# Transposing the remainder columns of the probabilities unsplit, two tiles at a time, and splitting them when they leave PSUM

### What is the reference?

```python
# q, k, v: (4, 8, 576, 64) f32; x: (2304, 512)
scores = 0.125 * q @ k.T                       # per head, 576 x 576
scores = where(scores >= max(scores) - tau, scores, -1e9)
attn = exp(scores - max); attn /= sum(attn) + 1e-9
x = (attn @ v), heads side by side
h = ((x @ w1) * (x @ w2)) @ w3 @ w_out         # first dense layer, 512 -> 1024 -> 512
h = h @ w_in;  g = h * sigmoid(h)              # second, 512 -> 2048 -> 512
out = g @ w_out2
```

### What does the change do?

GpSimd no longer splits the remainder columns. It normalises them from `prob` straight into `p_rem`, now 64 plain fp32 columns for each tile, and then the other 512 columns in place. The job "rem" transposes two tiles at once, as one block of 128 columns, so that it has two transposes in place of four; the even tiles land on partitions 0 to 63 and the odd ones on 64 to 127. ACT writes their high parts in two casts of 64 x 256, DVE then writes the low parts in two subtractions of 64 x 256, and now DVE releases the bank. The fifth tile's remainder is handled in the same way in `tr_ps`: the ACT cast covers 64 partitions and DVE gets a subtraction of 64 x 64.

```diff
--- before.py
+++ after.py
@@ -177,7 +177,7 @@
     v_raw, _ = place("v_raw", [P, NT, D], F32)
     qk_nat, _ = place("qk_nat", [P, 2, NT, 2 * D], F32R)
     qk_raw = qk_nat[:, :, :, :].bitcast(F32)
-    p_rem, _ = place("p_rem", [P, NT, 2 * REM], F32R)
+    p_rem, _ = place("p_rem", [P, NT, REM], F32)
     pv_tmp, _ = place("pv_tmp", [P, 2, HALF], F32)
     uo_hi, e = place("uo_hi", [P, 7, 2, NH], F32R, D0)
     uo_raw, _ = place("uo_raw", [P, 7, 2, NH], F32, e)
@@ -205,7 +205,7 @@
     v_hi_made, v_lo_made = sem("v_hi_made"), sem("v_lo_made")
     scores_ready, max_ready, thr_ready = sem("scores_ready"), sem("max_ready"), sem("thr_ready")
     exp_ready, masked, den_ready, inv_ready = sem("exp_ready"), sem("masked"), sem("den_ready"), sem("inv_ready")
-    normed, rem_hi_made, rem_lo_made = sem("normed"), sem("rem_hi_made"), sem("rem_lo_made")
+    normed, rem_hi_made = sem("normed"), sem("rem_hi_made")
     transposed, pt_hi_made, pt_lo_made = sem("transposed"), sem("pt_hi_made"), sem("pt_lo_made")
     pt_rem_made = sem("pt_rem_made")
     job_ready = [sem("job_ready0"), sem("job_ready1")]
@@ -601,12 +601,11 @@
         m, tile = rows(s), b * SLOTS + s
         pe.wait_ge(ident_made, 2)
         pe.wait_ge(normed, tile + 1)
-        pe.wait_ge(rem_lo_made, tile + 1)
         since(pe, pt_lo_made, tile - 1)
         for kt in range(FULL):
             last = nc.tensor.transpose(tr_ps[:, s % 2, kt * m:(kt + 1) * m], prob[0:m, s % 4, kt * P:(kt + 1) * P], ident[0:m, 0:m])
         if t == FULL:
-            last = nc.tensor.transpose(tr_ps[:, s % 2, FULL * m:FULL * m + m], p_rem[0:m, t, :].bitcast(F32), ident[0:m, 0:m])
+            last = nc.tensor.transpose(tr_ps[0:REM, s % 2, FULL * m:FULL * m + m], p_rem[0:m, t, :], ident[0:m, 0:m])
         last.then_inc(transposed, 1)
 
     def pe_job(pe, b, job):
@@ -626,9 +625,9 @@
                 last = nc.tensor.transpose(acc[:, n * P:(n + 1) * P], qk_nat[:, n, FULL, :].bitcast(F32), ident[:, :])
         elif kind == "rem":
 
-            pe.wait_ge(rem_lo_made, b * SLOTS + i * NT + FULL)
-            for t in range(FULL):
-                last = nc.tensor.transpose(acc[:, t * P:(t + 1) * P], p_rem[:, t, :].bitcast(F32), ident[:, :])
+            pe.wait_ge(normed, b * SLOTS + i * NT + FULL)
+            for n in range(FULL // 2):
+                last = nc.tensor.transpose(acc[:, n * P:(n + 1) * P], p_rem[:, 2 * n:2 * n + 2, :].rearrange("p t n -> p (t n)"), ident[:, :])
         elif kind == "pv":
 
 
@@ -814,13 +813,21 @@
                 wait_job(act, b, ("pv", h - 1, e))
         act.wait_ge(transposed, b * SLOTS + s + 1)
         if t == FULL:
-            nc.scalar.copy(pt_hi[:, FULL, FULL * P:S], tr_ps[:, s % 2, FULL * m:(FULL + 1) * m]).then_inc(pt_rem_made, 1)
+            nc.scalar.copy(pt_hi[0:REM, FULL, FULL * P:S], tr_ps[0:REM, s % 2, FULL * m:(FULL + 1) * m]).then_inc(pt_rem_made, 1)
         nc.scalar.copy(pt_hi[:, 0:FULL, t * P:t * P + m],
                        tr_ps[:, s % 2, 0:FULL * m].rearrange("p (a n) -> p a n", a=FULL)).then_inc(pt_hi_made, 1)
 
     def act_ab_hi(act, batch, half, m):
         wait_read(act, batch + 1, ("b", half, m))
         nc.scalar.copy(ab_hi[:, m, :], ab_f[:, m % 2, :]).then_inc(ab_hi_made, 1)
+
+    def rem_of(half, odd):
+
+        cols = pt_hi[half * REM:(half + 1) * REM, FULL, 0:FULL * P].rearrange("p (a b n) -> p a b n", a=2, b=2)
+        return cols[:, :, odd, :]
+
+    def rem_in(acc, odd):
+        return acc[odd * REM:(odd + 1) * REM, 0:2 * P].rearrange("p (a n) -> p a n", a=2)
 
     def act_job(act, b, job):
         bank, n = job_turn(b, job)
@@ -848,7 +855,8 @@
 
             nc.scalar.copy(pv_tmp[to, m, :], acc[of, 0:HALF]).then_inc(tmp_made, 1)
         elif kind == "rem":
-            nc.scalar.copy(pt_hi[:, FULL, 0:FULL * P], acc[:, :]).then_inc(bank_free[bank], 1)
+            nc.scalar.copy(rem_of(0, 0), rem_in(acc, 0))
+            nc.scalar.copy(rem_of(1, 1), rem_in(acc, 1)).then_inc(rem_hi_made, 1)
         elif kind == "a":
 
             nc.scalar.copy(a_sb[:, m % 2, :], acc[:, 0:HALF]).then_inc(bank_free[bank], 1)
@@ -1084,6 +1092,9 @@
         h, t = divmod(s, NT)
         m = rows(s)
         dve.wait_ge(pt_hi_made, b * SLOTS + s + 1)
+        if t == FULL:
+            nc.vector.tensor_tensor(pt_hi[REM:P, FULL, FULL * P:S], tr_ps[0:REM, s % 2, FULL * m:(FULL + 1) * m],
+                                    pt_hi[0:REM, FULL, FULL * P:S].bitcast(F32), ALU.subtract)
         nc.vector.tensor_tensor(pt_lo[:, :, t * P:t * P + m], tr_ps[:, s % 2, 0:FULL * m].rearrange("p (a n) -> p a n", a=FULL),
                                 pt_hi[:, 0:FULL, t * P:t * P + m].bitcast(F32), ALU.subtract).then_inc(pt_lo_made, 1)
 
@@ -1098,6 +1109,10 @@
             since(dve, x_lo_made[m], b * KX + i // 2 - (KX - 1))
             nc.vector.tensor_tensor(x_f[of, i // 2, m * HALF:(m + 1) * HALF], acc[of, 0:HALF], pv_tmp[of, m, :],
                                     ALU.add).then_inc(bank_free[bank], 1)
+        elif kind == "rem":
+            dve.wait_ge(rem_hi_made, b * H + i + 1)
+            nc.vector.tensor_tensor(rem_of(1, 0), rem_in(acc, 0), rem_of(0, 0).bitcast(F32), ALU.subtract)
+            nc.vector.tensor_tensor(rem_of(0, 1), rem_in(acc, 1), rem_of(1, 1).bitcast(F32), ALU.subtract).then_inc(bank_free[bank], 1)
         elif kind == "b":
             tile = ((b - 1) * 2 + i) * KF + m
             abank, an = job_turn(b, ("a", i, m))
@@ -1299,17 +1314,13 @@
 
         m, tile = rows(s), b * SLOTS + s
         wait_aside(pool, (consts_made, 5), (inv_ready, tile + 1))
-        p = prob[0:m, s % 4, :]
-        nc.gpsimd.tensor_scalar(p, p, row_inv[0:m, s % 2:s % 2 + 1], p_add[0:m, :], ALU.mult, ALU.add).then_inc(normed, 1)
-
-        pool.wait_ge(normed, tile + 1)
+        inv = row_inv[0:m, s % 2:s % 2 + 1]
         if s % NT == 0 and tile > 0:
             wait_job(pool, *((b, ("rem", s // NT - 1)) if s > 0 else (b - 1, ("rem", H - 1))))
         since(pool, transposed, tile - NT + 1)
-        nc.gpsimd.tensor_scalar(p_rem[0:m, s % NT, 0:REM], p[:, FULL * P:S], 1.0, 1.0, ALU.mult, ALU.mult).then_inc(rem_hi_made, 1)
-        pool.wait_ge(rem_hi_made, tile + 1)
-        nc.gpsimd.tensor_tensor(p_rem[0:m, s % NT, REM:2 * REM], p[:, FULL * P:S], p_rem[0:m, s % NT, 0:REM].bitcast(F32),
-                                ALU.subtract).then_inc(rem_lo_made, 1)
+        nc.gpsimd.tensor_scalar(p_rem[0:m, s % NT, :], prob[0:m, s % 4, FULL * P:S], inv, p_add[0:m, :], ALU.mult, ALU.add)
+        p = prob[0:m, s % 4, 0:FULL * P]
+        nc.gpsimd.tensor_scalar(p, p, inv, p_add[0:m, :], ALU.mult, ALU.add).then_inc(normed, 1)
 
     def pool_ab_lo(pool, batch, half, m):
         pool.wait_ge(ab_hi_made, (batch * 2 + half) * KF + m + 1)
```

### Where does the old version spend its time?

How to read it: one execution, slowest core, us unless ns; L and a number is a source line. 1 busy time by engine, 2 the same in 40 slices (tenths; PEclk the granted TensorE clock), 3 DMA queues, 4 the chain that set the end, 5 groups by cost and what they waited for, 6 DMA issues and landing times.

```text
span 1075.8 us, 20729 instructions
## 1 busy us (share of the span) xinstructions
PE 1036.8 (96%) x6960; PEld 980.8 (91%) x6960; DVE 700.1 (65%) x1622; ACT 598.4 (56%) x1213; POOL 574.0 (53%) x844
## 2 busy tenths in 40 slices
PE   5888889999999999999999999999999999999998
PEld 4878788999999999999999999999998999889997
DVE  6777777777767777777777542546658665775542
ACT  6566666766666666667666433343455445554432
POOL 6566667756657657657566421234445443444342
PEclk9999999999999999999999999999999999999999
DMA  6324231212212131211211021242213512231201
GB/s 185 96 75 127 80 76 40 50 50 49 47 52 57 30 80 29 62 47 37 61 43 45 23 80 37 75 149 79 66 52 100 175 46 72 79 126 51 80 20 58
DMA packets 112007, 74.97 MB, mean 70 GB/s; under 512 B 64544, under 2 KB 96288, under 8 KB 111904
## 3 DMA queue, kind: packets, MB, share of 16 engines
q1 hardware_dynamic: 111904, 73.66, 24.7%
HBM read 55.05 MB, written 9.44 MB: 60 GB/s over the span
## 4 chain that ended last, share of the span: by engine, by line
PE 86%; DVE 6%; issue 3%; ACT 3%; POOL 1%; DMA 0%; SPq 0%; DVEq 0%; ACTq 0%; POOLq 0%
PE acc_ps L664 19%; PE tr_ps L731 15%; PE sc_ps L758 11%; PE acc_ps L676 9%; PE acc_ps L646 6%; PE sc_ps L593 6%; PE acc_ps L758 5%; PE tr_ps L607 5%; PE acc_ps L696 4%; PE acc_ps L622 3%; DVE prob L1066 1%; DVE neg_max L1052 1%; DVE uo_lo L1189 1%; PE acc_ps L631 1%; PE acc_ps L648 1%
## 5 line engine op out<-in xcount | busy, mean ns | idle before, releaser
L1303 POOL TENSOR_SCALAR prob<-prob,row_inv,p_add 128x576 f32<-128x576 f32 (+1 forms) x160 | 133.4, 834 | 130.6 <-DVE row_inv L1081 130.6
L1362 POOL TENSOR_TENSOR g_lo<-gate,g_hi 128x384 fp32r<-128x384 f32 x96 | 103.3, 1086 | 106.1 <-ACT g_hi L964 106.1
L664 PE MATMUL acc_ps<-x_hi,w_hi 128*128 128x288 f32 x512 | 156.2, 305 | 3.2 <-POOL x_lo L1349 3.2
L664 PE MATMUL acc_ps<-x_lo,w_hi 128*128 128x288 f32 x512 | 150.9, 295 | 0.0
L664 PE MATMUL acc_ps<-x_hi,w_lo 128*128 128x288 f32 x512 | 150.9, 295 | 0.0
L1066 DVE SCALAR_TENSOR_TENSOR prob<-sc_ps,thresh,prob 128x576 f32<-128x576 f32 (+1 forms) x160 | 129.4, 808 | 19.8 <-ACT prob L806 19.7
L958 ACT ACTIVATE gate<-h_sb 128x384 f32<-128x384 f32 x96 | 50.5, 526 | 163.1 <-DVE h_sb L1203 163.1
L1052 DVE TENSOR_REDUCE neg_max<-sc_ps 128x1 f32<-128x576 f32 (+1 forms) x160 | 119.9, 749 | 21.8 <-PE sc_ps L593 21.8
L1203 DVE TENSOR_TENSOR h_sb<-tr_ps,part_sb 128x384 f32<-128x384 f32 x96 | 53.2, 554 | 120.9 <-PE tr_ps L731 120.8
L818 ACT CAST pt_hi<-tr_ps 128x512 fp32r<-128x512 f32 (+1 forms) x160 | 87.4, 546 | 69.4 <-PE tr_ps L607 68.4
L806 ACT ACTIVATE prob<-sc_ps,neg_max 128x576 f32<-128x576 f32 (+1 forms) x160 | 119.2, 745 | 12.1 <-DVE neg_max L1052 10.3
(11 more groups left out here) (130 smaller groups left out, 2866.3 us busy)
## 6 DMA issues: line engine op xcount, KB each, us to landing
w_f<-in_moe_w_in_dram SPq DMA_DIRECT2D x48, 256.0 KB, 4.4
wo_f<-in_moe_w_out_dram SPq DMA_DIRECT2D x24, 512.0 KB, 3.7
k_st<-k_st SPq DMA_DIRECT2D x62, 144.0 KB, 2.5
u_dram<-u_sb SPq DMA_DIRECT2D x32, 144.0 KB, 1.7
out_dram<-o_sb SPq DMA_DIRECT2D x18, 256.0 KB, 2.4
qk_nat<-in_q_dram SPq DMA_DIRECT2D x32, 128.0 KB, 2.1
qk_nat<-in_k_dram SPq DMA_DIRECT2D x32, 128.0 KB, 2.4
v_raw<-in_v_dram SPq DMA_DIRECT2D x32, 128.0 KB, 2.2
```

Source lines behind the costliest of these rows:

```text
L664: last = nc.tensor.matmul(acc[:, 0:HALF], w[:, kt, m * P:(m + 1) * P], x[:, kt, cols], start=(kt == 0 and w is hi and x is x_hi), stop=(kt ...
L1303: nc.gpsimd.tensor_scalar(p, p, row_inv[0:m, s % 2:s % 2 + 1], p_add[0:m, :], ALU.mult, ALU.add).then_inc(normed, 1)
L1362: nc.gpsimd.tensor_tensor(g_lo[g % 2][:, quarter, :], gate[:, quarter, :], g_hi[g % 2][:, quarter, :].bitcast(F32), ALU.subtract).then_inc ...
```

### How long did it take before?

| | before |
|---|---|
| time, median of 3 | 1077.49 us (1077.14 to 1077.5) |
| the profiled execution's own time | 1077.63 us |
| its span | 1075.8 us |
| busy, share of the span | PE 96%, PEld 91%, DVE 65%, ACT 56%, POOL 53% |
| TensorE clock granted, mean | 0.995 |

### What was expected?

The prediction took TensorE to bound the kernel from 330 to 550 us, with waits in the first batch. It summed 1077.5 + 3.6 (24 heads) + 1.5 (first batch) to about 1082.5 us, range 1075 to 1088 us.

### What happened to the run time?

Change in run time: +1.6%.

The changed kernel took 1094.33 us, median of 4 runs (1093.82 to 1094.87), against 1077.49 us (1077.14 to 1078.03): 1.0156 times the time before, 95% interval 1.0138 to 1.0173, so 16.8 us slower. The profiled execution took 1094.24 us, its span is 1092.3 us.

A forecast was written before the change was run, and what follows sets the result against it.

The forecast's parts named there:

- the two costs that the sum rests on: Net loss from the longer bank hold, 3.6 us over 24 heads, and 1.5 us put on the first batch.
- TensorE bounds the kernel behind the first batch, and two transposes fewer give back 0.22 us a head: From 330 to 550 us PE is busy 219.34 of 220 us; the saving is 5.3 us in 24 heads.
- The release comes 1.5 us after the transposes, so TensorE stalls 0.3 to 0.4 us a head: At the "rem" job's bank: stall against 0.22 us saved, net loss about 0.15 us a head, 3.6 us over 24.
- The forecast's own four pieces: In the bank's hold: two ACT casts of about 0.37 us each, then two DVE subtractions of about 0.41 us each.
- The added VectorE work is otherwise off the path: Most added DVE work costs nothing, since DVE is busy 160.08 of 220 us from 330 to 550 us.
- The first batch costs 1.5 us: In the first batch PE gains little because it already waits, and DVE and the bank come later: 1.5 us.
- The named way to the other side: Bank release within 1.13 us, keeping 5 to 6 us of PE saving: 1072 us; chance of faster by over 0.2%: 0.18.

### Why was the prediction wrong?

The forecast was slower, by 5 us, to 1082.5 us with a range of 1075 to 1088 us. The kernel became 16.8 us slower. The direction and the main mechanism held; the two costs that the sum rests on were too small, and one cost had no term. The step that failed is the length of the hold described next: 1.5 us in the forecast, 1.68 us measured, and in the first batch 1.5 us of cost against 6.7 us.

**The main cause** is that a bank of PSUM, where TensorE's results land, is held longer. TensorE's jobs share two banks, `acc_ps`, by turns. The remainder's transposes left in one ScalarE cast of 0.59 us, and the next piece in that bank loaded its weights 1.13 us after they ended. Now two casts and two VectorE subtractions stand before the release, one behind the other, and that piece loads its weights 1.73 us after they end. What this costs was measured on 22 steps, a step being the time from one head's remainder job to the next head's: they took 408.30 us before the change and 418.50 us after it. With ScalarE releasing the bank, and the same VectorE work left in place on operands outside it, they took 406.33 us, 12.2 us less than with the change, and the kernel 1082.24 us. With one cast taken out of the hold and all the work kept, the kernel took 1086.51 us and the 22 steps 8.2 us less, 0.37 us each. The forecast was 11.8 us short: 6.6 us behind the first batch (10.2 us in the 22 steps, where it had 3.6 us for 24 heads) and 5.2 us in the first batch. Step by step:

- *TensorE bounds the kernel behind the first batch, and two transposes fewer give back 0.22 us a head.* Right: their part of the chain went from 0.44 to 0.23 us, and the matmuls behind them start 0.22 us earlier within a head. With the hold taken away this saving appears as steps of 18.21 us in place of 18.39 us.
- *The release comes 1.5 us after the transposes, so TensorE stalls 0.3 to 0.4 us a head.* This is the step that failed. The release came 1.68 us after them, TensorE stalls 0.57 to 0.64 us, and the net loss is 0.37 to 0.44 us a head and not 0.15 us. The forecast's own four pieces add up to 1.56 us before any hand-over; it came to 1.5 us by allowing for overlap between neighbours on an engine, and there was none: the casts of 0.37 us start 0.38 us apart (458.60, 458.98), the subtractions of 0.42 us start 0.43 us apart (459.38, 459.81), and the instruction behind them starts 0.45 us later. Elsewhere both engines do overlap neighbours: a VectorE reduction of 0.75 us at 461.01 has its successor at 461.68, 0.67 us later, and in the kernel before a ScalarE cast of 0.21 us at 450.92 has its successor 0.11 us later. The two halves start on different partitions, 0 and 64. For VectorE, the Trainium skill, page "VectorE: DVE Perf Modes", section "Two Vector instructions with no wait between them", has a rule for this: an instruction whose input or output starts in another group of 32 partitions than the last one's is held until the earlier ones have finished. By that rule the second subtraction, which reads from partition 64 and writes to 0 after one that reads from 0 and writes to 64, cannot overlap; the trace agrees with 0.43 us between the starts for 0.42 us of duration. No run tried the same pieces without the change of partitions, so that this is the reason is not shown, for ScalarE least of all.
- *The added VectorE work is otherwise off the path.* Not quite. The fifth tile's subtraction of 64 x 64 delays the low part that the first product with v waits for, 0.20 us in ten of the 22 steps. With that tile's remainder done as before, the delay disappeared, the 22 steps took 1.6 us less and the kernel 1091.7 us, 2.6 us less. The forecast had no term for it. The subtractions of the other four tiles cost 1.2 us in the 22 steps, by the difference between the kernel that keeps them off the bank and the one that leaves them out.
- *The first batch costs 1.5 us.* It cost far more, 6.7 us in its eight steps. There VectorE reaches the remainder only after another job's split, so both subtractions, 0.86 us, stand before the release, and four steps without a clock drop took 0.46 to 0.55 us longer (19.68 in place of 19.22 us). This too is the hold: with ScalarE releasing the bank and the subtractions kept, two such steps took 19.43 and 20.88 us, against 19.72 and 21.38 us with the change and 19.21 and 20.88 us before. Taking one cast out of the hold brought nothing here, since the casts were over before VectorE came. With the subtractions left out such a step took 19.22 us again and not less: the saved transposes bring nothing where TensorE waits anyway. The first and the last of the eight steps lost 1.1 and 0.7 us; releasing the bank early did not bring that back (1.2 and 0.8 us), leaving the subtractions out did (both 0.3 us shorter than before), so there, by single traces, VectorE's work itself costs. The other two steps lost 1.2 and 1.6 us; each holds a stretch of 3.4 us at 1.2 GHz in the profiled run, at 53 and 114 us, where the run of the kernel before has none.

The sum of the two profiled runs: of the 10.2 us in the 22 steps, 8.6 us stay when the fifth tile is done as before, nearly all of them net hold, and 1.6 us go; 6.7 us are in the first eight steps; the rest of the kernel loses 0.6 us and gains 0.9 us. The gain lies behind the last head, where the run of the kernel before has a stretch of 3.4 us at 1.2 GHz, at 618 us, and the changed kernel's has none.

The named way to the other side, a release within 1.13 us through overlap, did not happen. When the hold was brought under it, the kernel still took 1078.83 us with VectorE's subtractions left out altogether, and not the 1072 us named: in the first batch there was nothing to gain, and two clock drops fell into it; and the fifth tile, still done in the new way, kept 0.20 us in ten of the 22 steps.

### What carries over to other kernels?

Where buffers are used strictly by turns, time the whole of what stands between the producer's end and the release, and compare it with the time until the next turn. Past that point it is paid in full where the engine that waits is the bound one, however idle the others are: a cast of 0.37 us taken out of the hold gave back 0.37 us a step behind the first batch, and nothing in it. When a copy out is cut into pieces on two engines, add the pieces at their full durations unless the rows show the same pair overlapping, and let each piece start behind its own predecessor: one wait moved was worth 8 us here. A saving on the bound engine counts only in the stages where it does not wait already. The Trainium skill, page "Perfetto Trace Analysis", section "Optimizing Tensor Performance", says that independent groups of matmuls should rotate through different banks so that the evacuation of one overlaps the matmuls of the next; this kernel does, with two banks, and its traces show how much that hides at this place: the next piece in the bank comes 1.13 us after these transposes, and what the evacuation took beyond that, TensorE waited.

### What did the hardware show that I had not expected?

The granted clock of TensorE dropped to its lower level (1.2 GHz) for 3.4 us at places in the first batch that have no such drop in the profiled run of the kernel before. Two stretches of the changed kernel (from:to and length in us, then busy time and count of TensorE, its weight loads, VectorE, ScalarE and GpSimd, the granted clock, the DMA share, GB/s):

```profile
50.00:60.00 10.00, 8.09 (x55) 7.48 (x54) 7.78 (x21) 7.26 (x17) 5.35 (x9) 0.83 0.18 73
110.00:120.00 10.00, 8.16 (x52) 7.07 (x50) 7.40 (x21) 6.46 (x14) 5.28 (x8) 0.83 0.04 14
```

The four variants of the changed kernel had one to three such drops in that batch; three of the four had one between 111 and 117 us, as the changed kernel has. Ahead of the drop at 53 us TensorE had been idle 1.91 us for a load, ahead of the one at 114 us 0.94 us for VectorE. But the kernel before was idle 1.85 and 0.93 us at the same places of its program and kept its clock; it had its own drop at 618 us, after 1.52 us idle. What the changed kernel has more, ahead of its second drop, is 0.28 us idle before the scores, where the saved transposes had stood. One drop added about 1.5 us to a head's step in the kernel without the subtractions (22.38 us in place of 20.88 us). The kernel with the bank released by ScalarE, the same program in 7 runs, spread by 8 us, in step with its mean clock (0.998 to 0.989), while 16 runs of the kernel before spread by 2.7 us (0.994 to 0.997). Whether the new gaps in TensorE's work bring the drops, or chance, was not tested.
